# An xLSTM layer with two expert layers: the order of the first stage, its first decay matrix and its output gates

## What was changed

- DVE starts with the scans: the memsets of `nought`, `state` and `ps_b` and its 14 semaphore increments come behind them. The transfers of the gates' rows are issued ahead of the increments on SP and ACT.
- Tile 0 takes its maxima from PE: DVE multiplies `m_row` with the identity (`maxima_of`), PE multiplies it with ones into two PSUM banks, ACT takes Exp from there into `decay`, and POOL masks `decay` itself. Tile 0 has no `load_mb` any more, and tile 1 is loaded ahead of the scans' result.
- The output gate is exp(-ln(1 + exp(-x))) in place of Sigmoid, with one table set for the whole kernel. Tiles 0 to 3 go first in one piece; the others come one tile at a time behind `fade` of tiles 1 to 8. Their inputs come in two more transfers, from SP's queue, behind the loads of tiles 2 and 3.
- The state is not read in tiles 0 and 1 (DVE copies in place of adding) and not updated in tiles 10 and 11.
- `keep_warm` stands in other places: 4, 4 and 5 products in place of 8 and 12.

```diff
             sp.wait_ge(zeroed, 1)
             load(0, 0)
+            load(1, 1)
             sp.wait_ge(gate_rows, 4)
...
-            load_mb(0, 0)
-            for u in range(1, U):
+
+            sp.sem_inc(mb_in[0], 16)
+            load_mb(1, 1)
+            for u in range(2, U):
                 load(u, u)
                 load_mb(u, u)
+            for n in range(1, NT // U):
+                sp.dma_start(gate_o[:, n * U:(n + 1) * U], og[:, n * U:(n + 1) * U]).then_inc(og_in[n], 16)
...
+            for n in range(2):
+                pool.wait_ge(first_faded, n + 1)
+                pool.affine_select(out=decay[:, 0, 4 * n:4 * n + 4], in_=decay[:, 0, 4 * n:4 * n + 4],
+                                   pattern=[[0, PAIRS], [1, P]], compare_op=ALU.is_ge, fill=zero, base=0,
+                                   channel_multiplier=-1).then_inc(first_masked, 1)
...
+            act.preload_act_table_set("natural_log_exp_and_others")
+
+            def gate(first, last):
+
+                o = gate_o[:, first:last]
+                act.wait_ge(og_in[first // U], 16)
+                act.activation(o, o, ACT.Exp, scale=-1.0).then_inc(gate_step, 1)
+                act.wait_ge(gate_step, gates_done[0] + 1)
+                act.activation(o, o, ACT.Ln, bias=1.0).then_inc(gate_step, 1)
+                act.wait_ge(gate_step, gates_done[0] + 2)
+                gates_done[0] += 2
+                act.activation(o, o, ACT.Exp, scale=-1.0).then_inc(gate_ready, 1)
+
+            gates_done = [0]
+            gate(0, U)
+
+
+            act.wait_ge(turned_copied, 1)
+            for n in range(2):
+                act.wait_ge(spread, n + 1)
+                for j in range(PAIRS):
+                    h = 2 * j + n
+                    last = act.activation(decay[:, 0, 4 * n + j], first_maxima[n][:, j * P:(j + 1) * P], ACT.Exp,
+                                          bias=aT[:, 0, h:h + 1], scale=-1.0)
+                last.then_inc(first_faded, 1)
...
             for t in range(NT):
-                fade(t)
+                if t >= 1:
+                    fade(t)
+                if 1 <= t <= NT - U:
+                    gate(t + U - 1, t + U)
                 if t >= 2:
                     copy_xT(t - 2)
...
-            dve.memset(nought[:], 0.0).then_inc(rows_set, 1)
-            dve.memset(state[:], 0.0).then_inc(rows_set, 1)
-            dve.memset(ps_b[:, 1], 0.0).then_inc(rows_set, 1)
...
+            for n in range(2):
+                dve.tensor_tensor(maxima_of[:, n], m_row[:, 0:P].unsqueeze(1).broadcast_to([ROWS, PAIRS, P]),
+                                  ident[0:ROWS, n:H:2].unsqueeze(2).broadcast_to([ROWS, PAIRS, P]),
+                                  ALU.mult).then_inc(spread_args, 1)
...
+                if t < B:
+                    dve.wait_ge(rows_set, 3)
+                    dve.wait_ge(update_done, done(t))
+                    dve.tensor_copy(state[0:KP, t % 2, 0:H], update).then_inc(state_ready, 1)
+                elif t < NT - B:
...
+            turn_gates(ps_r, a_row)
+            keep_warm(4)
+            for n in range(2):
+                pe.wait_ge(spread_args, n + 1)
+                pe.matmul(first_maxima[n], ones[0:ROWS], maxima_of[:, n].rearrange("r j s -> r (j s)"),
+                          start=True, stop=True).then_inc(spread, 1)
...
+                if t >= B:
+                    pe.wait_ge(state_ready, done(t - R))
...
+                if t == 0:
+                    keep_warm(5)
+                if t < NT - B:
+                    pe.wait_ge(kw_ready, done(t))
```

More of the change, by code:

```diff
@@ L231, in build @@
         i_in = sem("i_in")
-        og_in = sem("og_in")
-        sigmoids = sem("sigmoids")
+        og_in = [sem(f"og_in{n}") for n in range(NT // U)]
+        gate_step = sem("gate_step")
+        gate_ready = sem("gate_ready")
+        spread = sem("spread")
+        spread_args = sem("spread_args")
+        first_faded = sem("first_faded")
+        first_masked = sem("first_masked")
         small_in = sem("small_in")
@@ L320, in _ @@
         def _(sp):
+            sp.dma_start(f_row[:], gates[0]).then_inc(f_in, 16)
             for s in (*y_out, *s_out):
@@ L464, in _ @@
                                    ).then_inc(masked, 1)
+            zero = pool.to_reg(0.0)
+            for n in range(2):
[3 more added lines that the diff above has]
+                                   channel_multiplier=-1).then_inc(first_masked, 1)
+            pool.wait_ge(factors_ready, 1)
+            for t in range(NT):
+                u = t % U
+                if t < NT - B:
+                    pool.wait_ge(tile_in[u], 48 * (t // U + 1))
+                    pool.wait_ge(update_done, done(t - R))
+                    pool.tensor_tensor(
+                        kw[:, t % 2], kvo_sb[:, u, H * DV:KVO].rearrange("p (h d) -> p h d", h=H),
+                        factors[:, 0, t].unsqueeze(2).broadcast_to([P, H, D]), ALU.mult).then_inc(kw_ready, 1)
+                if t >= 1:
+                    mask(t, u)
+                if t < B or t >= NT - B:
+                    continue
                 pool.wait_ge(state_ready, done(t - R))
@@ L552, in _ @@
         def _(act):
+            act.dma_start(i_row[:], gates[1]).then_inc(i_in, 16)
+            act.dma_start(gate_o[:, 0:U], og[:, 0:U]).then_inc(og_in[0], 16)
             for s in (xT_ready, decay_ready, b_ysb, s_exp, s_sq, s_osb):
@@ L556, in _ @@
             act.sem_inc(b_relu, R)
-            act.dma_start(i_row[:], gates[1]).then_inc(i_in, 16)
-            act.dma_start(gate_o[:], og).then_inc(og_in, 16)
+            act.sem_inc(decay_ready, 1)
             act.wait_ge(zeroed, 2)
@@ L742, in _ @@
                               ).then_inc(factor_args, 1)
+            dve.memset(nought[:], 0.0).then_inc(rows_set, 1)
             dve.wait_ge(factors_ready, 1)
```

119 lines of the change are left out of this document (62 added, 57 removed).

## The program it belongs to

```python
m_new = np.maximum(f_gate[:, :, t] + m, i_gate[:, :, t])
f_stab = np.exp(f_gate[:, :, t] + m - m_new)
i_stab = np.exp(i_gate[:, :, t] - m_new)
C = f_stab * C + i_stab * outer(vt, kt)
n = f_stab * n + i_stab * kt
y[:, :, t] = sigmoid(o_gate[:, :, t]) * (C @ qt) / np.maximum(np.abs(n . qt), 1.0)
```

## The kernel as it stood

| what | value |
|---|---|
| median of 3 runs | 547.23 us (545.9 to 548.59) |
| the profiled execution | 545.34 us, its span 543.6 us |
| PE busy | 503.4 us, 93% of the span |
| DVE, ACT, POOL busy | 42%, 25%, 24% |
| chain that ended last | PE 87%, DVE 6%, issue 2%, DMA 2%, ACT 1%, POOL 1% |
| value products of tile 0, 1, 2 start | 22.93, 27.93, 33.70 us |
| last logits, token table, first block of stage 2 | 88.85, 107.56, 114.42 us |

### Its profile

The page is one execution under the profiler, slowest core; times in us unless marked ns, Lnnn a source line. Parts: engine busy times, 40 slices in busy tenths (PEclk is TensorE's granted clock), DMA queues, the critical chain, the costliest instruction groups (busy, mean ns, idle before and its releaser), DMA issues.

```text
span 543.6 us, 9910 instructions
## 1 busy us (share of the span) xinstructions
PE 503.4 (93%) x3479; PEld 396.1 (73%) x3480; DVE 229.8 (42%) x470; ACT 133.6 (25%) x281; POOL 131.3 (24%) x126
## 2 busy tenths in 40 slices
PE   2999994279999999999999999999997999999997
PEld 1899994268788887878888787888874566666665
DVE  6398886841212122121212212121207657657663
ACT  3455643001111121111112111111210223323341
POOL 2455440231212112121212212121027213213100
PEclk9999998599999999999999999999998999999999
DMA  6867753666777771111010111101033111211101
GB/s 210 282 203 253 251 163 119 219 194 221 247 236 249 231 249 55 39 41 39 27 53 27 41 39 41 39 27 53 12 122 96 38 36 48 60 36 48 37 13 37
DMA packets 33221, 60.19 MB, mean 111 GB/s; under 512 B 5600, under 2 KB 22336, under 8 KB 33072
## 3 DMA queue, kind: packets, MB, share of 16 engines
q1 hardware_dynamic: 24768, 42.72, 24.3%
q0 software_dynamic: 3136, 10.03, 6.6%
q10 hardware_dynamic: 5296, 7.17, 3.8%
HBM read 49.96 MB, written 9.95 MB: 110 GB/s over the span
## 4 chain that ended last, share of the span: by engine, by line
PE 87%; DVE 6%; issue 2%; DMA 2%; ACT 1%; POOL 1%; DVEq 0%; POOLq 0%; SPq 0%; ACTq 0%
PE ps_y L1191 25%; PE ps_a L1180 10%; PE ps_lr L1180 10%; PE ps_y L1240 10%; PE ps_y L1117 4%; PE ps_lr L1226 4%; PE ps_a L1226 4%; PE ps_lr L1175 3%; PE ps_a L1175 3%; PE ps_t L1147 3%; PE ps_a L1088 2%; PE ps_b L1249 2%; PE ps_lr L1073 2%; PE ps_b L1097 2%; DMA w_sb<-w 1%
## 5 line engine op out<-in xcount | busy, mean ns | idle before, releaser
L899 DVE COPY w_now<-w_sb 128x512 f32 (+1 forms) x62 | 48.5, 823 | 220.9 <-PE ps_lr L1180 109.8
L1191 PE MATMUL ps_y<-w_sb,features 128*128 x496 | 138.7, 433 | 0.6 <-ACT y_sb L621 0.6
L1191 PEld LDWEIGHTS ps_y<-w_sb,features 128*128 128x128 f32 x496 | 91.8, 190 | 35.5 <-issue 1.1
L501 POOL DMA_INDIRECT xg<-x_dram,token_idx x31 | 57.5, 1854 | 214.4 <-PE ps_t L1147 210.2
L1180 PE MATMUL ps_a<-xT,w_now 128*128 128x128 f32 x512 | 61.4, 278 | 0.0
L1180 PEld LDWEIGHTS ps_a<-xT,w_now 128*128 128x128 f32 x512 | 58.4, 192 | 1.9
L1180 PE MATMUL ps_lr<-xT,w_now 128*128 128x128 f32 x480 | 57.6, 278 | 0.0
L1180 PEld LDWEIGHTS ps_lr<-xT,w_now 128*128 128x128 f32 x480 | 54.7, 192 | 1.8
L1240 PE MATMUL ps_y<-wout_sb,hT 128*128 128x320 f32 x192 | 53.8, 433 | 0.9 <-DVE hT L997 0.9
L1240 PEld LDWEIGHTS ps_y<-wout_sb,hT 128*128 128x128 f32 x192 | 35.6, 190 | 15.1 <-issue 1.1
L621 ACT COPY y_sb<-ps_y 128x320 f32<-128x320 f32 x31 | 13.2, 425 | 126.8 <-PE ps_y L1191 126.8
(11 more groups left out here) (175 smaller groups left out, 546.0 us busy)
## 6 DMA issues: line engine op xcount, KB each, us to landing
w_sb<-w SPq DMA_DIRECT2D x8, 1280.0 KB, 6.3
w_sb<-w SPq DMA_DIRECT2D x16, 512.0 KB, 4.5
mb_sb<-m_dram SPq DMA_DIRECT2D x12, 512.0 KB, 5.5
y_dram<-y_sb ACTq DMA_DIRECT2D x31, 160.0 KB, 1.8
kvo_sb<-kvo SPq DMA_DIRECT2D x12, 324.0 KB
qk_sb<-qk SPq DMA_DIRECT2D x24, 160.0 KB
w_sb<-w SPq DMA_DIRECT2D x16, 128.0 KB, 5.4
gate_o<-og ACTq DMA_DIRECT2D x1, 1920.0 KB, 8.4
```

Source lines behind the costliest of these rows:

```text
L501: pool.indirect_dma_start(out=xg[:, b % 2], out_offset=None, in_=x_dram, in_offset=bass.IndirectOffsetOnAxis(ap=token_idx[:, b:b + 1], axis=0)
L899: last = dve.tensor_copy(w1_now[:, tiles], w.rearrange("p o a n -> p (o a) n"))
L1191: last = pe.matmul(ps_y[:, 0:DM], features[:, u, k], w.rearrange("p o n -> p (o n)"), start=(k == 0), stop=(k == FT - 1))
```

## Forecast, written ahead of the run

PE, busy 93% of the span, was taken as the bound. Terms -1.85 + 2.1 - 0.9 - 1.3 = -1.95 gave 543.4 from 545.34, or 545.3 from the median 547.23; forecast 545.0, range 542.5 to 548.

## Measured

New time over old: 0.9953, so close to no change.

The changed kernel took 544.74 us (median of 20 runs, 539.93 to 550.0), the kernel before in the same session 545.95 (20 runs, 542.87 to 548.59). The ratio is 0.9953, with a 95% interval of 0.993 to 0.9976: faster by about half a per cent, 1.3 to 3.8 us, which is at the edge of what I called a difference. The forecast was 545.0, with 2.2 us taken off the 547.23 of three runs. The number is well inside its range. Of the terms that it was summed from the largest is wrong, as the trace shows.

The account below looks back on a forecast made before the run.

Parts of the forecast that it names:

- value product of tile 2: Stage 1 on PE: starts at 31.85 instead of 33.70, behind ACT's wait for the gates' second part; -1.85.
- clock behind the wait: PE after its idle time before tile 2's value product: falls to the lower clock, costing 1.7 to 2.8; taken as +2.1.
- other tiles: Later tiles of stage 1: ACT's 4.4 per tile stays under PE's 5.66, so the gates are hidden; no term.
- state: Stage 1 on PE: updates of tiles 10 and 11 go, 0.44 each, -0.9; reading in tiles 0 and 1 worth nothing.
- router: Behind stage 1: the table load of 1.28 between Exp and Ln on ACT goes; -1.3.
- ahead of stage 2: Warming products before stage 2: no term in the sum; as a bound, 3.4 more at the lower clock costs 1.7.
- start of stage 3: No term in the sum; PE's 2.62 wait there, followed by clock 0.50, served as evidence for the clock's fall.
- the request for tile 1's maxima: Start of stage 1, SP's queue: spread maxima requested at 10.4 to 11.5, taken as 10.5; 13.43 in the kernel before.
- the one on the slower side: Late request (12.5), gates' part landing at 28.0, value product of tile 2 at 34.75: +3.3, to 550.5; chance 0.12.
- value product of tile 0: Start of stage 1 on PE: begins near 15.2 instead of 22.93, with tile 0's decay no longer going through DRAM.
- the rival without a bound: Transfers no bound, gates' part there by 20, value product of tile 2 at 26.0: -9.9, to 537.3; chance 0.16.
- ACT's wait: Stage 1, behind tile 1's decay: ACT idle from 18.95 to 25.1, until the gates' second part lands.

Follow-up runs that it names:

- Experiment 4: Changed kernel with the operands of tile 1 loaded behind the write of the maxima instead of ahead of it; 543.37 us, ratio 0.9948 to the kernel before.
- Experiment 1: Changed kernel with ACT making the gate of tile t + 1 behind decay and copy of tile t, from tile 3 on; 540.1 us, ratio 0.9907.
- experiment 3: Changed kernel with 18 unused products on PE in its wait for the copy, behind tile 2's state update; 544.1 us, ratio 0.9978.
- after: Profiled execution of the changed kernel itself, nothing further altered; it took 545.14 us.
- after_warm: Changed kernel with 8 more warming products behind stage 2's first block and 11 at the start of stage 3; 541.35 us, ratio 0.9918.
- tables_warm: The after_warm kernel with two more table loads on ACT in the router, between Exp and Ln; 545.5 us, ratio 0.9971 to the kernel before.
- warm_wait: The kernel of experiment 3: changed kernel with 18 unused products in PE's wait before tile 2's value product; 544.1 us.
- load1_late: The kernel of Experiment 4: changed kernel with tile 1's operands loaded behind the write of the maxima; 543.37 us.
- both_late: Changed kernel with the moves of Experiment 1 and Experiment 4 together; 540.2 us, ratio 0.99 to the kernel before.
- gates_late: The kernel of Experiment 1: changed kernel with later gates moved behind decay and copy on ACT; 540.1 us.
- og_early: Changed kernel with the second and third part of the gates' inputs requested at the start on ACT's queue; 541.56 us, ratio 0.9909.
- before_warm: Kernel before with 8 warming products behind stage 2's first block and 11 at the start of stage 3; 543.87 us, ratio 0.9977.
- state_warm: The before_warm kernel without state reading in tiles 0 and 1 and state updates in tiles 10 and 11; 543.66 us, ratio 0.9946.

## Afterwards

### Why the prediction was right in its number, and wrong in its terms

The sum had four terms. Against the profile and the runs:

| term | forecast | profile | what it is |
|---|---|---|---|
| value product of tile 2 | -1.85 | +1.03 | mis-sized |
| clock behind the wait | +2.1 | +2.2 (and 0.65 ahead of it, in the row above) | right here; 1.4 in two other profiles |
| other tiles | 0 | +0.4 | not settled |
| state | -0.9 | -1.3 | right, low |
| router | -1.3 | -1.28 | right |
| ahead of stage 2 | 0 | +0.12 | right |
| start of stage 3 | 0 | -1.59 | a draw, no part of the change |
| sum | -1.95 | -0.4 | |

**The step that failed** is the request for tile 1's maxima, "I take 10.5". It was 12.39. I had written that the loads of tiles 0 and 1 lie ahead of the write in the same queue, gave the request up to 11.5, and took the lower end. Experiment 4 shows that the load of tile 1 makes the write take 4.6 instead of 2.0 (3.8 to 5.2 in five profiles with it ahead of the write, 2.0 to 2.1 in the three with it behind). From the request to the landing it was 15.25 for 14.6, inside the bound. Together the landing was 27.64 instead of 25.1, 2.5 late. From there to the value product of tile 2 the working gave 6.75; it was 6.98, of which 0.65 is the logits at the lower clock (1.39 to the value product, where it is 0.74 at the full one).

**The rival that came true in part** is the one on the slower side: its conditions were a request at 12.5 and a landing at 28.0, from 27.0 on it decides, and its value product of tile 2 at 34.75 is nearly the measured 34.62. It was priced at 550.5, since it also took a lower stretch ahead of stage 2 (1.7, which was 0.12) and less for the state. It was also counted from 547.23, where 20 runs gave 545.95. I gave it 0.12, too little for something that rested on the length of one write, and on a row of it taken with less in the queue. The chances don't quite add up either: half of 0.12 beyond the limit would be 0.06 slower, not 0.08.

**A second miss did no harm.** The value product of tile 0 was forecast at 15.2 and came at 19.61, that of tile 1 at 24.31 for 20.25. PE's two spreads of the maxima reached ACT at 11.89 and 13.53, not by 10.7, the scores started only behind them and two more groups, at 14.81, and five warming products (16.82 to 19.2) stood ahead of the state update and the value product, though DVE's weighted scores were done by 18.4. As ACT then waited until 27.64 this cost nothing here. It is the limit that is left when the gates are moved: tile 2 at 30.2 to 31.2 in three kernels, and not at the 26.0 of the rival without a bound. That rival also counted one tile's operands less in the queue; ahead of the gates' part there are five groups of the same sizes as ahead of the operands of tile 3 before.

**What stood.** Tile 1 came 3.6 earlier and it was worth nothing; the gain went into ACT's wait, named with its place, its length (forecast 6.2, measured 5.95) and its releaser. Experiment 1 shows the mechanism: take the gates from between two decays and the value product of tile 2 comes 4.3 earlier, the last logits 6.9, and the time falls from 544.74 to 540.1. The clock fell around that wait, as forecast; experiment 3 gives its price behind the value product as 2.3, and two other profiles give 1.4. That the start of the kernel before runs at the lower level (16 pieces of 0.21) was read from the length of the products; the granted clock of its profile says 1.00 there. The table load was worth its 1.28. The rule in the Trainium skill that I had weighed for the clock (TensorE: Matmul & The Clock Gate, what to do against throughput drops in mid-kernel) held here for the wait of 3.99; the waits of 2.0 to 2.7 below did not decide it one way.

**Why the number was right.** In good part by luck. The value product of tile 2 came 2.9 later than in the sum, the other terms were off by 0.3 together, and the profile's start of stage 3 gave back 1.6 that were no part of the forecast. The 545.0 was also counted from 547.23, 1.3 above what 20 runs gave; from 545.95 the same 2.2 lead to 543.7. By the profile alone, without that draw, the change costs about 1.2. By the runs it gains: 1.3 to 3.8 by the ratio, 1.2 by the medians, and 2.5 to 3.2 with the two short waits filled. The two don't contradict each other, since the executions of the changed kernel differ by more than the change is worth, and the profiled one, with 6.83 at the lower clock in stage 1, is in the middle of them. The mean clock of its 20 runs goes from 0.966 to 0.981, and the time with it (the kernel before is given by its 67 runs in the sessions of the experiments):

```text
mean clock   changed kernel: runs, mean us    kernel before: runs, mean us
0.981        3   540.3                        0    -
0.978        5   541.6                        36   545.3
0.975        5   544.5                        16   546.4
0.972        5   546.5                        15   547.2
under 0.970  2   549.9                        0    -
```

The best of its runs is 2.7 us under the best of before (539.9, 542.6), the worst is slower than any of them (550.0, 548.9). 3.41 at the lower clock is 0.003 of the mean clock. A fit over the runs of all kernels here, each kernel around its own mean, gives 1.6 us for each such stretch, about half of 3.41, as for a PE at work throughout. By itself the changed kernel gives 2.2, more than a stretch can cost, and the kernel before 1.0. So the clock isn't the whole of the spread, and something goes with it in the changed kernel. What else it is isn't shown; one thing that does move is the start, where the value product of tile 3 was at 42.46, 40.80 and 42.52 in three profiles of the same program (after, after_warm, tables_warm). I had put the clock into the sum as one term with one value; it should have been a chance of one or two stretches at each place where PE waits.

### What to carry to other kernels

An engine that makes two things for the consumer, one urgent and one not, gives them in program order: before putting work with its own transfer between two urgent steps, ask when that transfer lands, and put it behind the last urgent step whose data are there sooner. A transfer's time read from a row belongs to the queue as it was then; if the change issues it earlier, read what is in flight at that moment. Where a few runs of one kernel are 5 us apart, look for short waits of PE in the traces and fill them before measuring a change of 2 us; here that brought the changed kernel's runs from 10 to 5 apart, but those of tables_warm, filled too, were still 7 apart. And when the last thing to wait for is gone, look for what then bounds the place before moving more transfers.

### What was not expected of the hardware

- A wait of PE of 2.0 to 2.7 is followed by a stretch at the lower clock in some profiles and not in others, where nothing near it was changed. At the start of stage 3 PE waited 2.62 in the kernel before (clock 0.50 in the next stretch), 2.60 in warm_wait (0.50), 2.59 in load1_late and both_late (0.50), and 2.60 in the changed kernel, 2.68 in gates_late and 2.59 in og_early (1.00 in all three). Behind the first block the wait was 2.01 in all seven, with the lower clock behind it in warm_wait, load1_late, both_late and gates_late. With 8 small products in the wait behind the first block and 11 in the one at the start of stage 3 it stayed at 1.00 behind both, in all five profiles that have them. In og_early the clock fell behind a wait of 1.81 in stage 1.
- Products that nobody needs made the kernel faster: 19 of them, 4.6 us of PE in two waits (1.95 and 2.62), took 2.0 to 3.4 off the median of three kernels, 1.3 to 1.9 by the ratios. In none of the three pairs do the intervals part, but all three point the same way.
- The write of the maxima (two transfers of 24 KB) came back after 2.03 to 2.09 with the operands of one tile ahead of it in SP's queue (three profiles), after 3.82 to 5.23 with those of two (five profiles), and after 7.88 with another 1280 KB in ACT's queue (og_early). In the kernel before, with one tile's in SP's queue and 1920 KB of gates in ACT's, it was 3.03, and 2.39 and 3.37 in before_warm and state_warm, which start alike.
